# Attention rows stored in natural column order: one norm product for three columns, and weight loads in four pieces

## What was changed

Within each row of `x_rows` (256 numbers, four heads) the order of the columns was: first half of every head, then second half of every head. It becomes head by head. The norm's product is then one VectorE instruction on three columns in place of three on one column each. Rows of `w1` are loaded in the order that matches; as a unit's 128 rows no longer lie evenly in DRAM, each unit is loaded as four DMAs of 32 rows, and for equal counts those of `w2` are too, for all experts. The table of `g_norm` gets other halves in its two columns, and a plain copy `g_all` of it serves `w_gate`; small DMAs at the start go from 5 to 11 ahead of `gwg`. TensorE multiplies the four blocks of x in another order.

```diff
-    w1_v = w1.rearrange("e (c p) f -> e c p f", p=128)
+    w1_v = w1.rearrange("e (a b n c p) f -> e a b n c p f", a=2, b=2, n=2, p=32)
...
             if unit < DC:
-                src = w1_v[bass.ds(e, 1), 2 * (unit % 2) + unit // 2].rearrange("a p f -> p (a f)")
-                sp.dma_start(raw[:, u], src).then_inc(raw_in[u], 16)
+                for part in range(4):
+                    src = w1_v[bass.ds(e, 1), unit % 2, part % 2, part // 2, unit // 2].rearrange("a p f -> p (a f)")
+                    sp.dma_start(raw[32 * part:32 * part + 32, u], src).then_inc(raw_in[u], 16)
             else:
-                src = w2_v[bass.ds(e, 1), unit - DC].rearrange("a p i d -> p (a i) d")
-                sp.dma_start(raw[:, u].rearrange("p (i d) -> p i d", i=2), src).then_inc(raw_in[u], 16)
+                for part in range(4):
+                    rows = slice(32 * part, 32 * part + 32)
+                    src = w2_v[bass.ds(e, 1), unit - DC, rows].rearrange("a p i d -> p (a i) d")
+                    sp.dma_start(raw[rows, u].rearrange("p (i d) -> p i d", i=2), src).then_inc(raw_in[u], 16)
...
             for n in range(2):
                 part = slice(R * n, R * n + R)
+                act.dma_start(g_all[part], g_norm[:, None]).then_inc(const_in, 16)
                 for col in range(2):
-                    act.dma_start(g_tab[part, col:col + 1], g_norm[:, None]).then_inc(const_in, 16)
+                    for at in (R * n, R * n + 32):
+                        act.dma_start(g_tab[at:at + 32, col:col + 1], g_norm[32 * col:32 * col + 32, None]).then_inc(const_in, 16)
...
-            dve.wait_ge(const_in, 80)
-            nc.vector.tensor_scalar(gwg[:], wg[:], g_tab[:, 0:1], None, ALU.mult).then_inc(const_made, 1)
+            dve.wait_ge(const_in, 16 * 11)
+            nc.vector.tensor_scalar(gwg[:], wg[:], g_all[:], None, ALU.mult).then_inc(const_made, 1)
...
-                    for jj in range(W):
-                        b, j = (W * o + jj) // J, (W * o + jj) % J
-                        if b > 1 and j in (PIECE[0][0], PIECE[1][0]):
-                            dve.wait_ge(x_out[b % 2][0 if j == 0 else 1], 16 * (b // 2))
-                        nc.vector.tensor_tensor(
-                            xb[:, (W * o + jj) % RING].rearrange("p (g h i) -> p h g i", g=2, h=PAIRS),
-                            outs(o)[:, :, jj, 0:DH].rearrange("p h (g i) -> p h g i", g=2),
-                            scale[:, :, jj].unsqueeze(2).unsqueeze(3).to_broadcast([128, PAIRS, 2, 32]), ALU.mult).then_inc(x_normed, 1)
+                    b, j = W * o // J, W * o % J
+                    if b > 1 and j in (PIECE[0][0], PIECE[1][0]):
+                        dve.wait_ge(x_out[b % 2][0 if j == 0 else 1], 16 * (b // 2))
+                    nc.vector.tensor_tensor(
+                        xb[:, W * o % RING:W * o % RING + W].rearrange("p j (h i) -> p j h i", h=PAIRS),
+                        outs(o)[:, :, :, 0:DH].rearrange("p h j i -> p j h i"),
+                        scale.rearrange("p h j -> p j h").unsqueeze(3).to_broadcast([128, W, PAIRS, DH]), ALU.mult).then_inc(x_normed, W)
...
-                        rows = slice(128 * c, 128 * c + 128)
+                        piece = 2 * (c % 2) + c // 2
+                        rows = slice(128 * piece, 128 * piece + 128)
```

More of the change, by code:

```diff
@@ L179, in moe_program @@
     eps = att("eps", [128, 1], F32)
+    g_all = att("g_all", [128, 1], F32)
     turn_f = att("turn_f", [128, 128], F32)
@@ L818, in _ @@
                     unit = HIGH_AT[s]
-                    act.wait_ge(raw_in[unit % 2], 16 * (unit // 2 + 1))
+                    act.wait_ge(raw_in[unit % 2], 64 * (unit // 2 + 1))
                     if unit < DC:
-                        made = nc.scalar.mul(ew[:, unit, 0, :], raw[:, unit % 2], g_tab[:, 0:1])
+                        made = nc.scalar.mul(ew[:, unit, 0, :], raw[:, unit % 2], g_tab[:, unit // 2:unit // 2 + 1])
                     else:
@@ L1051, in split_part @@
                     if cols.start == 0:
-                        dve.wait_ge(raw_in[u], 16 * (qn + 1))
+                        dve.wait_ge(raw_in[u], 64 * (qn + 1))
                     made = nc.vector.tensor_scalar(hi_part, raw[:, u, cols], g_tab[:, bass.ds(qn % 4, 1)], None, ALU.mult)
```

## What the kernel has to compute

```python
kv = np.einsum('bhsd,bhse->bhde', k, v)            # 8 batches, 8 heads, 576 tokens, 64 wide
out = np.einsum('bhsd,bhde->bhse', q, kv)
rms = np.sqrt(np.mean(out * out, axis=-1, keepdims=True) + 1e-06)
x = (out / rms * g_norm)                           # then heads side by side: x is [4608, 512]
...
logits = x @ w_gate + modality_bias[modality_id]
e_idx = np.argmax(logits, axis=1)                  # one of 8 experts; gate_w is its probability
for e in range(E):
    mask = e_idx == e
    h = np.maximum(x[mask] @ w1[e], 0.0)           # w1[e] is [512, 1024]
    out[mask] = gate_w[mask, None] * (h @ w2[e])   # w2[e] is [1024, 512]
...
gate = 1.0 / (1.0 + np.exp(-(x @ w_gate)))         # gated layer, 512 to 1536 to 512
return (gate * (x @ w_val) @ w_out)
```

## Where the time went without the edit

| What | Before |
|---|---|
| median time of 3 runs | 1459.74 us (1456.2 to 1465.48) |
| the profiled execution: its time, its span | 1456.46 us, 1454.7 us |
| TensorE matmul busy | 1368.7 us (94%) |
| VectorE busy | 902.0 us (62%) |
| ScalarE busy | 437.5 us (30%) |
| GpSimd busy | 297.1 us (20%) |
| busy share of the 16 DMA engines, 30 to 60, 60 to 90, 90 to 120, 120 to 150 us | 0.95, 0.92, 0.70, 0.40 |
| TensorE busy of 30 us, 90 to 120, 120 to 150, 210 to 240 us | 22.57, 16.34, 30.00 us |
| granted TensorE clock, 90 to 120, 120 to 150, 210 to 240 us | 0.89, 0.71, 1.00 |

### Its profile

One profiled execution on the slowest core, in us unless ns is written; L12 is line 12 of the kernel. 1 busy time (PEld: TensorE's weight loads), 2 busy tenths in 40 slices (PEclk: granted clock), 3 DMA queues, 4 the chain that ended last, 5 costly groups with the idle time before them and its releaser, 6 DMA issues.

```text
span 1454.7 us, 25145 instructions
## 1 busy us (share of the span) xinstructions
PE 1368.7 (94%) x8290; PEld 1127.6 (78%) x8291; DVE 902.0 (62%) x1491; ACT 437.5 (30%) x744; POOL 297.1 (20%) x352
## 2 busy tenths in 40 slices
PE   4776789999999999998999999999999999999997
PEld 4665678788888888786788888888878888888886
DVE  2577877778578765467855566555655556655551
ACT  3664213222222223244321133212332223322131
POOL 0055354444444443212010010100101001010011
PEclk9897899999999999999999999999999999999999
DMA  9893366767467757399884440844408444044420
GB/s 340 333 365 115 97 198 207 217 206 210 143 202 213 208 171 175 101 340 324 289 239 152 152 170 12 239 152 152 177 7 238 152 152 173 8 181 152 152 80 30
DMA packets 132438, 262.70 MB, mean 181 GB/s; under 512 B 20201, under 2 KB 85737, under 8 KB 126209
## 3 DMA queue, kind: packets, MB, share of 16 engines
q1 hardware_dynamic: 72928, 200.20, 41.0%
q10 hardware_dynamic: 48224, 31.71, 8.2%
q0 software_dynamic: 11200, 29.69, 6.3%
HBM read 179.44 MB, written 51.73 MB: 159 GB/s over the span
## 4 chain that ended last, share of the span: by engine, by line
PE 75%; DVE 9%; DMA 5%; issue 5%; ACT 3%; DVEq 1%; ACTq 1%; SPq 0%; POOLq 0%; POOL 0%
PE ps L1773 31%; PE ps L1753 17%; PE ps L1575 11%; PE ps L1561 10%; PE ps L1743 2%; DMA mixes<-mix 1%; DMA vt<-in_v 1%; DMA wraw<-in_moe_w_out 1%; PE ps L1541 1%; PE ps L1599 1%; DVE ew L1053 1%; PE ps L1785 1%; DVE ssum L1189 1%; DVEq L1318 1%; PE ps L1615 1%
## 5 line engine op out<-in xcount | busy, mean ns | idle before, releaser
L1773 PE MATMUL ps<-a_hi,st 128*128 128x512 f32 x1344 | 421.6, 389 | 1.7 <-issue 1.1
L1773 PEld LDWEIGHTS ps<-a_hi,st 128*128 128x128 f32 x1344 | 252.3, 188 | 55.5 <-issue 1.7
L1773 PE MATMUL ps<-a_lo,st 128*128 128x512 f32 x672 | 261.5, 389 | 0.0
L1753 PE MATMUL ps<-wo,shi 128*128 128x512 f32 x816 | 255.5, 394 | 6.3 <-DVE slo L1438 5.5
L1575 PE MATMUL ps<-ew,hhi 128*128 (+1 forms) x640 | 198.6, 392 | 6.9 <-DVE hlo L1241 6.9
L1561 PE MATMUL ps<-ew,xhi 128*128 (+1 forms) x640 | 199.6, 393 | 3.3 <-DVE xlo L1159 3.3
L1753 PEld LDWEIGHTS ps<-wo,shi 128*128 128x128 f32 x816 | 154.5, 190 | 42.9 <-DVE slo L1438 5.5
L745 POOL DMA_INDIRECT out<-ot,out_tok x36 | 35.9, 998 | 723.8 <-ACT ot L921 718.6
L1753 PE MATMUL ps<-wo,slo 128*128 128x512 f32 x408 | 161.5, 396 | 0.0
L1773 PEld LDWEIGHTS ps<-a_lo,st 128*128 128x128 f32 x672 | 126.2, 188 | 26.2
L1575 PEld LDWEIGHTS ps<-ew,hhi 128*128 128x128 f32 x640 | 120.6, 189 | 33.3 <-issue 8.4
(11 more groups left out here) (242 smaller groups left out, 1810.0 us busy)
## 6 DMA issues: line engine op xcount, KB each, us to landing
st<-mixes SPq DMA_DIRECT2D x48, 1792.0 KB, 7.3
raw<-in_moe_w SPq DMA_DIRECT2D x64, 512.0 KB, 3.8
hq<-h ACTq DMA_DIRECT2D x160, 128.0 KB
mixes<-mix SPq DMA_DIRECT2D x24, 512.0 KB, 8.9
xg<-xs ACTq DMA_DIRECT2D x146, 64.0 KB
kt<-in_k SPq DMA_DIRECT2D x8, 1152.0 KB, 9.0
vt<-in_v SPq DMA_DIRECT2D x8, 1152.0 KB, 11.6
qt<-in_q SPq DMA_DIRECT2D x8, 1152.0 KB, 7.7
```

The costliest lines, as they stand in the source:

```text
L1753: last = mm(ps[:, 4 + m, :], s[:, rows], wo[f // 2][:, w, f % 2], start=(f == 0 and w == 0 and s is shi[slot]), stop=(f == GC - 1 and s is ...
L1773: last = mm(bank_of(f, idx), st[f % 2][:, at:at + 128], x[:, idx, k, :], start=(k == 0 and w == 0 and x is a_hi), stop=(k == 1 and w == 1))
```

## On the chip

New time over old: 1.0053, so slower.

The changed kernel takes 1467.51 us (median of 20 runs) against 1459.17 us for the kernel before: ratio 1.0053, 95% interval 1.0043 to 1.0062, so 8.3 us slower. The span of the profiled execution goes from 1454.7 to 1463.0 us, again 8.3 us.

A forecast was written before the change was run, and what follows sets the result against it. Attention was taken as bound by its loads until about 90 us, then by engine hand-offs including VectorE's norm products; experts by TensorE. Product saving 1 us, start and expert loads costing nothing, gave 1459 us, range 1453 to 1466.

The forecast's parts named there:

- The product saves 0.13 us a step, 1 us in the end: Attention stage, VectorE: one 768-element norm product takes 0.95 us against 1.08; 3.0 us over 24 steps, 1 us counted.
- some fourteen: Attention stage: of 24 steps, about this many lie under the loads, so their savings were not counted.
- Later constants are absorbed at the start: Start: six more small transfers delay VectorE's constants by 2 to 4 us, disappearing in 5.5 us of idling.
- A unit lands about 1.0 us later, for three more issues: Expert weight loads: three added issues of 0.33 us each, on top of a unit's 3.8 us.
- Nothing is lost there: Expert stage: loads of 4.8 us fit into the 7.8 us left by splitting a pair every 11.9 us.
- the slack that the prediction counted: Expert stage: a pair per 11.9 us, splitting takes 4.1, leaving 7.8 us for loads of 4.8 us.
- The prediction's way to a slower time, 18 us: Start and attention: first row sum some 11 us late, seven units delaying keys and values 1.0 us each; 1478 us.

## Afterwards

### Why the prediction was wrong

Forecast were 1459 us and a range of 1453 to 1466 us; measured were 1467.5 us, 8.3 us slower where about 1 us faster was forecast. The main cause of the loss: each unit of weights goes to SBUF in four pieces of 32 neighbouring partitions, and while such pieces are under way the 16 DMA engines, busy all the time, move 228 to 295 GB/s in place of 384 to 401 (from 34 to 40 us). In the attention stage, whose first 90 us its own loads fill, that delays the end by 7.1 us (last logits at 155.34 against 148.23 us). With these pieces alone in the kernel before it took 1467.51 us (ratio 1.0057); with the same pieces written to every fourth partition, all else of the edit equal, 1462.59 us (ratio 1.0011, interval 0.9996 to 1.0026), and the rate was 383 to 405 GB/s. The traces agree with one another: in the four kernels whose pieces are 32 or 64 neighbouring partitions the last logits come at 155.3 to 156.7 us, in the four others at 148.2 to 151.1 us.

The packet records of the traces say the same. The seven units that come in among other loads do so in packets of 4 KB. Their median per unit was 159 to 164 ns before, 260 to 295 ns in the changed kernel, and 159 to 161 ns with every fourth partition written. For the packets of queries, keys and values (2304 bytes) that ran at the same time, the medians were 93 to 98 ns before and up to 161 ns after. So the engines were not idle: packets took longer, those of the other loads too.

- **The product saves 0.13 us a step, 1 us in the end: the first is right, the second not contradicted.** It fell from 1.08 to 0.95 us, as forecast from the row sum over as many elements. With all of the change but the pieces the kernel took 1457.31 us, 0.16% less (interval 0.02 to 0.31%), which is 0.3 to 4.5 us; the forecast 1 us lies in it. That the product alone saves this was not measured, and in that run's trace the last logits come at 150.41 us, no earlier than before. One reading was a little off: twelve steps, not some fourteen, were done by 90 us (36 of the 72 products).
- **Later constants are absorbed at the start: right.** They came 2.0 us later, the modality table 2.5 us later, and the first row sum 0.18 us later.
- **A unit lands about 1.0 us later, for three more issues: this step failed.** The price of cutting a load was taken as SyncE's time for the added issues alone; the transfer was taken as unchanged, without a reason. The issues cost nothing measurable: with four DMAs per unit cut by columns, whose issues took 2.33 us against 1.89 us for the 32-row pieces of the same unit, the kernel took 1459.85 us (ratio 1.0010, at most 1.0027). The transfer is what changed: at one unit, some 1.9 us of the engines' time are lost, an estimate from the three slow stretches of 2 us (295, 228 and 286 GB/s) against 390 GB/s. Two pieces of 64 partitions were no better than four of 32, 1470.39 us (ratio 1.0072).
- **"Nothing is lost there", of the expert stage: right for the changed kernel.** The last split starts 7.1 us later, as much as attention ends later, although the busy share of the DMA engines from 300 to 400 us rises from 0.63 to 0.75 for 187 and 194 GB/s. There the slower transfers fit into the slack that the prediction counted. It is less sure in general: in the traces of the three other kernels with neighbouring pieces the stretch from the last logits to the last split is 2.8 to 5.9 us longer than before, against -1.3 to 1.7 us where the pieces are not neighbours or the loads whole. Why was not tested.
- **The attention stage was left out of the sum of the loads.** That the engines are 0.92 to 0.95 busy until 90 us was used only to say that savings disappear under the loads. But where the engines are full, lost transfer time can delay the end of the stage. The prediction's way to a slower time, 18 us, had SyncE's issues hold the loads up there, seven units by 1.0 us, and the constants come 17 us later. The place and the number of units were right, the mechanism was not, and the constants came only 2.0 us later; that 7 x 1.0 us is near the measured 7.1 us is luck. Seven units at 1.9 us would make 13 us; 7.1 us of it reach the end of attention. Gaps without loads, as from 58 to 62 us before the change (at most 40 GB/s), are a likely place for the rest, but that was not tested.

The Trainium skill's page "SBUF — State Buffer", section "Door 1: The DMA port swizzle", gives each of 16 ports into SBUF eight partitions, two groups of four; 0 to 31 reach 8 ports, 0 to 63 the same 8. Worked out from its table, every fourth partition reaches all 16. The runs agree with this: 32 and 64 neighbours both bring the loss, with intervals that overlap, and every fourth partition does not. Its measured 189 GB/s for 32 partitions is for a DMA of 1 MiB; the slowest stretches seen here, in which other loads ran too, are not far from it (193 GB/s with the pieces alone, 170 with every fourth row read). The traces show no port, so that the ports are the reason is argued and not shown.

Two other explanations fall. Reading one stretch of 128 KB in place of 512 KB is not it: with every fourth row read into the same 32 partitions the kernel took 1467.51 us (ratio 1.0044). TensorE's granted clock is not it either: from 24 to 124 us its mean is 0.85 before and 0.76 after, but 0.79 both with whole loads in the changed kernel (1457 us) and with the pieces in the kernel before (1467 us).

### What to carry to other kernels

A DMA into some of the partitions is not priced by its bytes and its issue alone: where the DMA engines are full, look at the bytes per second in the stretch in which it runs, not at the busy share, which was 1.05 at 392 and 1.03 at 228 GB/s. If a tile has to be loaded in pieces while other loads run, cut it by columns, or let each piece take every fourth partition; halves and quarters of neighbouring partitions brought the same loss, and other counts were not tried. Here the change without its pieces is worth 0.3 to 4.5 us; a layout that needs no such pieces should keep that, but none was run.

### What the runs showed that was not expected

- Two loads of 64 partitions were not better than four of 32: ratios 1.0072 (1.0048 to 1.0097) and 1.0057 (1.0036 to 1.0078).
- Four times as many DMAs, with packets of 1 KB in place of 4 KB, cost at most 0.27% (1.0010, interval 0.9992 to 1.0027), although in the stretches from 48 to 56 us of that run, where the next unit was loaded, 320 to 341 GB/s were moved.
- SyncE's time for one issue of a unit's piece depends on the destination: 316 ns for 32 neighbouring partitions, 469 ns for 64, 472 ns for every fourth, 333 ns for all 128. Why was not tested.
